# Turning, splitting and gating x inside the attention groups of a three-stage kernel

## The edit

y no longer goes through DRAM. ScalarE copies it in three parts of 16 features, TensorE turns it after each chunk (`turn_x`), ScalarE copies it to `x_raw`, and GpSimd makes the high and low parts. The logits of a group are made in the next group between `write` and y, and turned back after that. The features of x, and so the rows of w1, take another order, `feature_rows`: w1 is loaded in six DMAs per slice of 128 columns in place of one. The first expert's weights are loaded and split within the last group (ScalarE the high parts, GpSimd the low ones). `prepare` is gone. The first chunk's residual stands ahead of the composition. The folds are spread over three groups in place of five, and the steps of the norms of a later group take other places in the inverse. Some tiles share space.

```diff
-NORMS = (0, 1, 2, 3, 9, 10, 11, 12, 13, 14, 15, 16)
+NORMS = (8, 9, 10, 11, 22, 23, 24, 25, 26, 27, 28, 29)
...
+def feature_rows(a):
+    by_head = a.rearrange("(j h i d) m -> h i j d m", h=2, i=PARTS, d=D // PARTS)
+    for h in range(2):
+        for i in range(PARTS):
+            yield (2, HEADS[h], by_head[h, i]) if i == 2 else (h, HEADS[i], by_head[h, i])
...
-        FOLD_BODIES = 5
+        FOLD_BODIES = 3
...                                                        # sync
                 if not nxt:
                     sp.wait_ge(upd_done, TURNS * g)
+                    sp.wait_ge(made, at_q(g) + TURN)
+                    sp.wait_ge(inv_ready, 2 * g + 2)
+                    for f in range(FC):
+                        for k, rows, src in feature_rows(w1[0][:, f * 128:(f + 1) * 128]):
+                            sp.dma_start(w_raw[rows, 0, f, k * 128:(k + 1) * 128], src).then_inc(w_loaded, 16)
+                    sp.dma_start(w_raw[:, 1], w2[0].rearrange("(f p) n -> p f n", p=128)).then_inc(w_loaded, 16)
...                                                        # gpsimd
+            def split_x(g, c):
+                part = slice(c * B * CHUNK, (c + 1) * B * CHUNK)
+                pool.wait_ge(copied, AT["x", (g, c)] + 2)
...
+                pool.tensor_copy(x_hi[:, g, :, part], x_raw[:, g, :, part]).then_inc(x_high, 1)
+                pool.wait_ge(x_high, GROUP * g + c + 1)
+                pool.tensor_tensor(x_lo[:, g, :, part], x_raw[:, g, :, part], x_hi[:, g, :, part].bitcast(F32), ALU.subtract
+                                   ).then_inc(x_low, 1)
+
+            def split_w(i):
+                m, fs = i % 2, slice(i // 2 * 2, i // 2 * 2 + 2)
+                pool.wait_ge(w_high, i + 1)
+                pool.tensor_tensor(w_lo[:, m, fs], w_raw[:, m, fs], w_hi[:, m, fs].bitcast(F32), ALU.subtract).then_inc(w_low, 1)
...
+                if g > 0:
+                    split_x(g - 1, 1)
+                split_x(g, 0)
                 if nxt:
                     values(g + 1, 1 - par)
+                else:
+                    for i in range(FC):
+                        split_w(i)
+                    split_x(g, 1)
...                                                        # scalar
                     take(g, (4 * c + 4,))
+                    take_x(g, c)
+                    if c == 0 and g > 0:
+                        take_back(g - 1)
+                    if c == 0 and not nxt:
+                        act.wait_ge(w_loaded, 16 * (2 * PARTS * FC + 1))
+                        for i in range(FC):
+                            m, fs = i % 2, slice(i // 2 * 2, i // 2 * 2 + 2)
+                            act.copy(w_hi[:, m, fs], w_raw[:, m, fs]).then_inc(w_high, 1)
...                                                        # tensor
+            def turn_x(g, c):
+                at = AT["x", (g, c)]
+                pe.wait_ge(y_ready, TURNS * g + QUADS * c + QUADS)
+                out = bank(at, 0)
+                for b in range(B):
+                    mm = pe.transpose(out[:, b * 128:(b + 1) * 128], y[:, b, 0:2].rearrange("q i n -> q (i n)"), ident[:])
+                mm.then_inc(made, 1)
+                out = bank(at, 1)
+                for b in range(B):
+                    for head in HEADS:
+                        mm = pe.matmul(out[head, b * CHUNK:(b + 1) * CHUNK], y[head, b, 2], ident[head, head],
+                                       start=True, stop=True)
+                mm.then_inc(made, 1)
...
             def body(g, par, nxt, nxt2):
                 fill(g, 0)
-                compose(g, par)
                 for c in range(GROUP):
...
-                    fill(g, 4 * c + 1)
+                    if c:
+                        fill(g, 4 * c + 1)
                     for b in range(QUADS):
                         pe.wait_ge(state_ready, turn + b + 1)
                         quad(b, (k_turned[par], state)).then_inc(resid_done, 1)
+                    if c == 0:
+                        fill(g, 1)
+                        compose(g, par)
                     fill(g, 4 * c + 2)
...
                     fill(g, 4 * c + 3)
+                    if c == 0 and g > 0:
+                        logits(g - 1)
                     pe.wait_ge(masked, GROUP * g + c + 1)
...
                         quad(b, (k_rows[g % AHEAD], delta), cols=D).then_inc(upd_done, 1)
+                    turn_x(g, c)
+                    if c == 0 and g > 0:
+                        back(g - 1)
...
             loop(body)
+            logits(GROUPS - 1)
+            back(GROUPS - 1)
...                                                        # route, sync
             sp.wait_ge(low1, r + 1 + FC)
-            sp.dma_start(dst1.rearrange("q (k m) -> q k m", k=K), src1).then_inc(st1_loaded[s], 16)
+            for k, rows, src in feature_rows(w1[e][:, f * 128:(f + 1) * 128]):
+                sp.dma_start(stage1[rows, s, k * 128:(k + 1) * 128], src).then_inc(st1_loaded[s], 16)
```

More of the change, by code:

```diff
@@ L44, with attention @@
 LAG = 2
-def attention(nc, q, k, v, beta, x_rows, v3, v_out, v3o, w1, w2, early):
+def feature_rows(a):
[3 more added lines that the diff above has]
+            yield (2, HEADS[h], by_head[h, i]) if i == 2 else (h, HEADS[i], by_head[h, i])
+def attention(nc, q, k, v, beta, v3, v_out, v3o, w_gate, w1, w2, x_hi, x_lo, weights, shares, place):
     def by_slot(a):
@@ L76, in sem, with reuse @@
             return ctx.enter_context(nc.semaphore(name))
+        first_free = [place[2]]
+        def reuse(name, *shape):
+            at = first_free[0]
+            first_free[0] = at + 4 * math.prod(shape)
+            return nc.alloc_sbuf_tensor_at(name, [128, *shape], F32, offset=at)
+        k_rows = [reuse(f"k_rows{i}", SLOTS, D) for i in range(2)] + [sb("k_rows2", [128, SLOTS, D])]
+        k_turned = [reuse("k_turned0", SLOTS, CHUNK), sb("k_turned1", [128, SLOTS, CHUNK])]
+        gram = [reuse("gram0", SLOTS, CHUNK), sb("gram1", [128, SLOTS, CHUNK])]
+        k_pad, q_pad = reuse("k_pad", B * H, HALF), reuse("q_pad", B * H, HALF)
+        l_prob = reuse("l_prob", BLK, BLK)
         ident = sb("ident", [128, 128])
@@ L103, in attention @@
         gd = sb("gd", [128, SLOTS, BLK])
+        square = gd[:].rearrange("q p t -> q (p t)")[:, 0:PAIRS * D].rearrange("q (p d) -> q p d", d=D)
+        gate_raw = sb("gate_raw", [128, K, E])
+        gate_hi = sb("gate_hi", [128, K, 128], F32R)
+        gate_lo = sb("gate_lo", [128, K, 128], F32R)
+        logit_t = sb("logit_t", [E, T])
         delta = sb("delta", [128, QUADS, QP, D])
         state = sb("state", [128, QUADS, QP, D])
-        y = sb("y", [128, PAIRS, D])
+        y = sb("y", [128, B, PARTS, QP * D // PARTS])
         banks = [ctx.enter_context(nc.psum_tensor(f"bank{i}", [128, 512], F32)) for i in range(8)]
         prep_bank, v3_bank, v3o_bank = banks[4:6], banks[6], banks[7]
[L110 to L115, removed]
+        tile3 = 4 * 3 * K * T
+        v_out_sb = nc.alloc_sbuf_tensor_at("v_out_sb", [128, FC, DM], F32, offset=place[0] + tile3)
+        v3o_sb = nc.alloc_sbuf_tensor_at("v3o_sb", [128, 2, DM], F32, offset=place[0] + tile3 + 4 * FC * DM)
+        v3_sb = nc.alloc_sbuf_tensor_at("v3_sb", [128, 2, F], F32, offset=place[1] + tile3)
+        v3_turned = nc.alloc_sbuf_tensor_at("v3_turned", [128, 2, F], F32, offset=place[1] + tile3 + 8 * F)
+        x_raw = nc.alloc_sbuf_tensor_at("x_raw", [128, TILES, K, T], F32, offset=place[1])
+        w_raw = nc.alloc_sbuf_tensor_at("w_raw", [128, 2, FC, DM], F32, offset=place[2] + 8 * FC * DM)
+        w_hi, w_lo = weights[:, 0:2], weights[:, 2:4]
         consts_zero, consts, earlier_ready = sem("consts_zero"), sem("consts"), sem("earlier_ready")
@@ L130, in attention @@
         y_done, y_ready = sem("y_done"), sem("y_ready")
-        y_stored = [sem(f"y_stored{i}") for i in range(QUADS)]
+        gate_loaded, gate_zero, gate_ready = sem("gate_loaded"), sem("gate_zero"), sem("gate_ready")
+        x_high, x_low, w_high, w_low = sem("x_high"), sem("x_low"), sem("w_high"), sem("w_low")
         upd_done, state_ready = sem("upd_done"), sem("state_ready")
@@ L145, in attention @@
         TURN, WIDE, COMPOSE = PAIRS // 4, SLOTS // 8, 4
-        BODY = COMPOSE + 2 * (TURN + WIDE)
+        ORDER = [("keys", 0, TURN + WIDE), ("queries", 0, TURN + WIDE), ("keys", 1, TURN + WIDE)]
+        for g in range(GROUPS):
+            ORDER += [("compose", g, COMPOSE)] + [("logits", g - 1, 1)] * (g > 0) + [("x", (g, 0), 2)] + [("back", g - 1, 1)] * (g > 0) + [("x", (g, 1), 2)]
+            ORDER += [("queries", g + 1, TURN + WIDE)] * (g + 1 < GROUPS) + [("keys", g + 2, TURN + WIDE)] * (g + 2 < GROUPS)
+        ORDER += [("logits", GROUPS - 1, 1), ("back", GROUPS - 1, 1)]
+        AT = {(kind, g): sum(n for _, _, n in ORDER[:i]) for i, (kind, g, _) in enumerate(ORDER)}
         def at_k(g):
-            return 0 if g == 0 else BODY * g - COMPOSE
+            return AT["keys", g]
         def at_q(g):
```

(104 more changed lines are left out.)

199 lines of the change are left out of this document (36 added, 163 removed).

## The computation

```python
for t in range(S):                                  # attention, per batch and head
    y[:, :, t] = einsum('bhd,bhde->bhe', q[:, :, t], state)
    v_old = einsum('bhde,bhd->bhe', state, kt)
    state = state + bt * einsum('bhd,bhe->bhde', kt, vt - v_old)
x = y.transpose(0, 2, 1, 3).reshape(B * S, H * D)   # 3072 x 384
P = exp(x @ w_gate - max); 8 rounds of row and column normalisation
out = sum over e of P[:, e] * (relu(x @ w1[e]) @ w2[e])
a = out @ v1;  b = out @ v2;  result = (a * b @ v3) @ v_out
```

## Baseline

| | |
|---|---|
| time, median of 3 runs | 2355.25 us (2354.09 to 2358.32) |
| the profiled execution's own time | 2342.97 us |
| its span | 2341.2 us |
| busy TensorE / VectorE / ScalarE / GpSimd | 95% / 29% / 22% / 20% |
| granted TensorE clock, mean | 0.96 |

### Its profile

How to read it: one execution, slowest core, us unless ns; L and a number is a source line. 1 busy time by engine, 2 the same in 40 slices (tenths; PEclk the granted TensorE clock), 3 DMA queues, 4 the chain that set the end, 5 groups by cost and what they waited for, 6 DMA issues and landing times.

```text
span 2341.2 us, 41566 instructions
## 1 busy us (share of the span) xinstructions
PE 2229.4 (95%) x16566; PEld 1861.9 (80%) x16566; DVE 684.7 (29%) x1292; ACT 517.8 (22%) x953; POOL 464.6 (20%) x393
## 2 busy tenths in 40 slices
PE   4889897899999999999999999999999999999996
PEld 3777777678888888888888888888888888788885
DVE  6766552632122222222222222222222222311111
ACT  2333333311211121121121112112112111322221
POOL 1210011211311130141131113114103211422321
PEclk7787797999999999999999999999999999999998
DMA  9454434010110020020011002002000100100000
GB/s 151 81 91 74 73 53 128 33 47 9 33 35 9 8 63 6 9 63 9 4 35 37 9 8 59 9 9 63 9 4 29 43 9 4 54 14 14 14 20 20
DMA packets 210568, 84.38 MB, mean 36 GB/s; under 512 B 155184, under 2 KB 203312, under 8 KB 210480
## 3 DMA queue, kind: packets, MB, share of 16 engines
q1 hardware_dynamic: 208464, 78.35, 14.7%
q10 hardware_dynamic: 2016, 4.72, 0.6%
HBM read 71.94 MB, written 11.11 MB: 35 GB/s over the span
## 4 chain that ended last, share of the span: by engine, by line
PE 79%; issue 1%; DVE 1%; POOL 0%; DVEq 0%; ACT 0%; POOLq 0%; ACTq 0%
PE mbank L1070 33%; PE mbank L1084 33%; PE mbank L1241 9%; PE mbank L1256 4%; DVE sums L1008 0%; POOL early L928 0%; DVE early L992 0%; DVE h_lo L983 0%; DVE x_lo L1203 0%; ACT h_hi L957 0%; DVE stage L1219 0%; DVEq L707 0%; DVE sums L1011 0%; POOL sums L922 0%; POOL sums L916 0%
## 5 line engine op out<-in xcount | busy, mean ns | idle before, releaser
L983 DVE SCALAR_TENSOR_TENSOR h_lo<-mbank,h_hi 128x512 fp32r<-128x512 f32 x384 | 265.5, 692 | 962.4 <-ACT h_hi L957 962.3
L957 ACT ACTIVATE h_hi<-mbank 128x512 fp32r<-128x512 f32 x384 | 229.5, 598 | 1264.7 <-PE mbank L1070 1264.7
L1070 PE MATMUL mbank<-x_hi,w_hi 128*128 x1152 | 450.5, 391 | 12.6 <-DVE h_lo L983 11.1
L1070 PE MATMUL mbank<-x_hi,w_lo 128*128 x1152 | 449.9, 391 | 0.0
L1070 PE MATMUL mbank<-x_lo,w_hi 128*128 x1152 | 449.7, 390 | 0.0
L1084 PE MATMUL mbank<-h_hi,w_hi 128*128 128x512 f32 x1152 | 448.4, 389 | 0.0
L1084 PE MATMUL mbank<-h_hi,w_lo 128*128 128x512 f32 x1152 | 448.3, 389 | 0.0
L1084 PE MATMUL mbank<-h_lo,w_hi 128*128 128x512 f32 x1152 | 448.1, 389 | 0.0
L928 POOL TENSOR_TENSOR early<-early 128x512 f32 (+1 forms) x144 | 182.8, 1299 | 1119.2 <-DVE early L992 1092.6
L1070 PEld LDWEIGHTS mbank<-x_hi,w_hi 128*128 128x128 f32 x1152 | 217.1, 188 | 59.1 <-issue 14.0
L1070 PEld LDWEIGHTS mbank<-x_hi,w_lo 128*128 128x128 f32 x1152 | 217.5, 189 | 45.1
(11 more groups left out here) (135 smaller groups left out, 1828.7 us busy)
## 6 DMA issues: line engine op xcount, KB each, us to landing
stage<-in_moe_w_dram SPq DMA_DIRECT2D x128, 192.0 KB, 2.6
early<-p_rows SPq DMA_DIRECT2D x48, 256.0 KB, 3.2
k_pad<-in_k_dram SPq DMA_DIRECT2D x12, 384.0 KB, 7.0
k_rows<-in_k_dram SPq DMA_DIRECT2D x24, 192.0 KB, 4.8
q_pad<-in_q_dram SPq DMA_DIRECT2D x12, 384.0 KB, 6.8
v_raw<-in_v_dram SPq DMA_DIRECT2D x24, 192.0 KB, 4.4
x_rows<-y SPq DMA_DIRECT2D x96, 48.0 KB, 2.5
early<-x_rows SPq DMA_DIRECT2D x6, 768.0 KB, 5.9
```

The source lines that it names most:

```text
L957: act.activation(h_hi[:, f % RING], banks[f % 2][:], ACT.Relu).then_inc(high_h, 1)
L983: dve.scalar_tensor_tensor(h_lo[:, f % RING], banks[f % 2][:], 0.0, h_hi[:, f % RING].bitcast(F32), ALU.max, ALU.subtract).then_inc(low_h, 1)
L1070: mm = pe.matmul(banks[f % 2][:], w[:, f, rows], x[:, k, tile], start=first, stop=(k == K - 1 and x is xl))
```

## Expected

The prediction saw attention as a serial chain through six groups, mostly set by TensorE waiting for ScalarE and VectorE, plus the gap before routing. 2355 - 19 (gap) - 10 (groups) = 2326 us, range 2308 to 2342.

## Measured

Slower: a run takes 0.76% more time than it did.

The kernel became slower: 2368.53 us after (median of 7 runs, 2365.16 to 2376.61) beside 2353.53 us before (7 runs, 2346.30 to 2358.32). The ratio is 1.0076, with a 95% interval of 1.0057 to 1.0095. That is 15.0 us more where 29 us less was forecast.

A forecast was written before the change was run, and what follows sets the result against it.

The forecast's parts named there:

- The tail: From last y to routing: 36 us, most of it moving inside the groups; routing starts at 412 us, 19 us earlier.
- the serial piece: GpSimd in the last group splits first chunk (3.9 us), weights (15.6 us), second chunk (3.9 us), from 383 to 406 us.
- The sixth group: Last group: second chunk stalled by 48 loads at 0.38 us (18 us), counted at 5 us, only in the slower case.
- way to slower: Attention: inserted work costs 6 us in each of six groups, plus 5 us last-group stall; 2377 us, chance of slower 0.04.
- I expect 4 us of that back per group: Inside each group: residual runs while ScalarE works on the composition, regaining 4 of the 6.0 us before delta's copy.
- Net I take 2 us per group off the chain, 10 us in all.: Attention groups: 4 us residual gain less logits, turns and denser folds leaves 2 us per group, 10 us in all.
- the turns of x: Inside a group: two turns of about 1.2 us, counted against the residual's gain.
- The logits: Inside a group: at most 3.5 us, partly under waits, counted against the residual's gain.
- The denser folds: First three groups: counted against the residual's gain, with no size of their own.
- The sum: Whole kernel: 2355 - 19 (gap before routing) - 10 (groups) = 2326 us.

## Afterwards

### Why the prediction was wrong

29 us less were forecast and 15.0 us more measured, 44 us apart. Two things were wrong: routing, which the prediction put at nothing, cost 13.9 us, and the attention groups, which it had 10 us shorter, became longer by about as much as the tail behind them shrank.

The main cause of the measured 15.0 us is in routing. w1 is loaded in six DMAs per slice since its rows follow the new order of features, and 28 issues, 24 of them such pieces, stand on SyncE ahead of the fetch of the shares. That fetch came 24.1 us after the store of the shares began instead of 8.3, VectorE waited 13.0 us for it, and the stage grew by 13.9 us. With the same small loads issued earlier, where SyncE is idle, the kernel took 2354.29 us (ratio to before 1.0013, 0.9998 to 1.0028) instead of 2368.53: nearly the whole loss is gone. With whole slices it took 2354.44 us.

Without that loss the change would only break even, so the forecast gain has to be found as well. Point by point:

- *The tail.* Forecast was a routing start 19 us earlier, with GpSimd's splits of the first chunk, the weights and the second chunk as the serial piece. The tail from the last y to routing did shrink by 23.0 us (35.9 to 12.9), more than forecast. The splits of the weights did not hold it, since GpSimd had finished them and waited 3.3 us for the second chunk's x; the split of that chunk did, for TensorE then waited 3.3 us for it. So the tail shrank for the reason given, and only the last of the three serial pieces stayed in it. But routing started at 443.0 us instead of the forecast 412, because y itself ended 34.7 us later.
- *The sixth group.* It grew by 11.5 us. The prediction had a stall of its second chunk by 48 loads only as part of its way to slower, at 0.38 us per issue and 5 us in all. An issue took 0.57 us (27.48 us for 48). ScalarE waited 7.7 us for the weights and then cast for 6.0 us before it turned to the second chunk, 13.7 us together; the first chunk was 2.2 us faster than before. With three loads for w1 that wait of ScalarE was gone, but TensorE paused for 3.7 us ahead of it, and the group took 41.9 instead of 44.7 us.
- *"I expect 4 us of that back per group", of the 6.0 us between the composed inverse and delta.* This step failed. With the residual put back behind the composition, the kernel took 2371.1 us, 2.6 us more and within the intervals, and the first five groups together 3.3 us more, not 20. The 6.0 us were read as if the residual were all of it and TensorE free during the composition. TensorE is not free there; the composition starts behind the residual and ends later, in the fourth group by as much as was saved (delta after 13.4 us beside 13.5), in the fifth by most of it (12.1 beside 12.8).
- *"Net I take 2 us per group off the chain, 10 us in all."* With the 4 us gone, this failed, too: by the traces the first five groups grew by 23.8 us. The largest share is that of the turns of x. The prediction priced a turn rightly (about 1.2 us; TensorE takes 1.3), but each of the ten stands on the chain in full. In every one of the five groups the second chunk's subtraction starts 6.1 us after the first state update instead of 4.2 to 4.6, and the copies of the queries 3.5 to 5.0 us after the second instead of 1.9 to 3.8, if the kernel before with its folds in three groups is the measure: 2.7 to 3.5 us per group, 15.0 in all. That the turns are what fills these gaps is read from their place in TensorE's order; a run without them was not made. The logits make 7.6 us (the sum of the periods with the logits behind the groups is 316.5 instead of 324.1 us). The denser folds make 5.9 us in the traces, but at most 5 by the times.
- *The sum.* By the traces the stages give +23.8, +11.5, -23.0 and +13.9 us, and -0.6 before the first composition, 25.6 in all. The trace of before is of an execution 10.6 us under the median, so the medians differ by 15.0 only, and the 23.8 us of the first five groups may be too large by up to that much. The 13.9 us of routing are not: with the fetch of the shares late that stage took 1923.3 to 1924.0 us in three traces, and with whole slices of w1 1909.0 to 1909.9 in four.

The gap that a turn lengthens, in VectorE's timeline of the fifth group (start us, duration us; the first update of the state and the second chunk's first subtraction), before:

```profile
337.26 0.35 DVE L471 TENSOR_TENSOR state<-state,bank 112x192 f32<-112x192 f32 x1 [4.81 <-PE bank L627]
341.49 0.35 DVE L465 TENSOR_TENSOR delta<-v_raw,bank 128x192 f32<-128x192 f32 x1
```

and after:

```profile
356.73 0.35 DVE L552 TENSOR_TENSOR state<-state,bank 112x192 f32<-112x192 f32 x1 [7.97 <-PE bank L743]
362.85 0.35 DVE L546 TENSOR_TENSOR delta<-v_raw,bank 128x192 f32<-128x192 f32 x1
```

The way to slower that the prediction named (inserted work costs the chain 6 us in each group, and the last group stalls) was close to what happened in the attention stage: by the traces 4.8 us per group over five groups and a stall in the sixth. That its 2377 us came near the measured 2368.5 is in part luck, since it has nothing for routing. It was held for unlikely because the work put into TensorE's chain was taken as partly hidden, although no idle stretch that could hold it had been named, group by group.

### What to carry to other kernels

A change of layout upstream also changes the number of DMAs downstream; count the issues, at the issue time that the trace shows, and look at what stands behind them in the same queue's order, even in a stage whose arithmetic is untouched. Moving work from an exposed phase into a serial chain saves only what fits into that chain's idle time on the engine that does it; here, by the traces, 23 us were taken off the tail and 35 us put into the groups. Moving a step ahead of another on the same in-order engine gains little when the second then starts as much later: here 3.3 us over five groups, where 20 were forecast.

### What the runs showed of the hardware

Issuing a small DMA is not cheaper than issuing a large one. A 32 KB piece took SyncE 0.57 us (3.44 us for six, 27.48 us for 48), and 0.7 to 0.8 us right behind the store of the shares (4.23 to 4.63 us for six); a 192 KB slice took 0.38 to 0.45 us. The Trainium skill, "DMA: Bandwidth & Descriptors", section "Rules for kernel authors", says to coalesce small transfers, since under 64 KB one pays mostly overhead. This case agrees, with 0.57 us for 32 KB beside 0.38 to 0.45 for 192 KB. The overhead that counted was the time on the issuing engine ahead of a load that was needed first, not the transfer: with the same 32 KB pieces issued at another time the kernel took 2354.29 us instead of 2368.53.

Work that fills TensorE can be free by way of its clock. In the fifth group, after a stretch in which TensorE worked with pauses, y ran at the 1.2 GHz level (granted clock 0.50, 1.71 us per piece); behind the logits' nine matmuls of 512 columns it ran at 2.4 GHz (1.00, 0.93 us per piece), and the group took no longer with the logits than without (51.5 beside 52.2 us). In the second and third group, where the mean granted clock was 0.92 and 0.87 with the logits and 0.93 and 0.95 without, there was no clock to win, and taking the logits out made each group 4.8 us shorter. The Trainium skill, "TensorE: Matmul & The Clock Gate", section "What's actually happening", puts it as "the default state is throttled, and activity releases the throttle"; the two stretches agree.
